# Attention with sink keys: the sinks of a head's four far query tiles in one transposition and one block-diagonal product

## The diff under test

The exponential writes the probabilities of all six tiles of a head to one tile in SBUF. After the last exponential of a head ScalarE drains and gathers the sink columns of the four far tiles into a [128 x 16] tile. TensorE transposes this once, ScalarE copies the [16 x 128] result out of PSUM, and one product with a [16 x 256] block diagonal of v's first 4 rows (from the host) is added to the outputs of the four far tiles in PSUM. The third transposition and the third product of each far tile go, and copies of transposed probabilities are at most 256 columns wide instead of 384. In ScalarE's order the copy of the transposed sinks stands between the exponential of step 6 (or 0) and the cast of q.

```diff
--- before.py
+++ after.py
@@ -16,7 +16,7 @@
 MASKED = -8.0e9
 
 
-def attention_then_two_moes(nc, qT, kT, v, mod_id, mod_bias, wg1, w1a, w2a, wg2, wg2T, w1b, w2b, out):
+def attention_then_two_moes(nc, qT, kT, v, v_first, mod_id, mod_bias, wg1, w1a, w2a, wg2, wg2T, w1b, w2b, out):
 
 
     HEADS, D, S = qT.shape
@@ -35,6 +35,7 @@
     WIN_PREV, SINK = P, 4
     SCALE = 1.0 / float(D) ** 0.5
     G = 2 * QB
+    FAR = QB - 2
     SB = 3
     HALF = 65536.0
     TRIES = [41, 40, 40, 41, 40, 40]
@@ -82,10 +83,8 @@
 
         masked_scores = [sb(f"masked{a}", [P, 2 * P + SINK]) for a in range(2)]
         neg_max = [sb(f"neg_max{a}", [P, 1]) for a in range(2)]
-        probs = [sb(f"probs{a}", [P, 2 * P + SINK]) for a in range(2)]
         prob_sum = [sb(f"prob_sum{a}", [P, QB]) for a in range(2)]
         probs_t = [sb(f"probs_t{a}", [P, 3 * P]) for a in range(2)]
-        v_sink = [sb(f"v_sink{a}", [P, D]) for a in range(2)]
         x_pair = sb("x_pair", [P, QB, P])
         x_pair_t = sb("x_pair_t", [P, QB // 2, P])
         wg1_sb = sb("wg1", [P, DC, E])
@@ -208,6 +207,10 @@
             kh = [sb_early(f"kh{a}", [P, QB, P + SINK], F32R) for a in range(2)]
             kl = [sb_early(f"kl{a}", [P, QB, P + SINK], F32R) for a in range(2)]
             v_sb = [sb_early(f"v{a}", [P, QB, D]) for a in range(2)]
+            probs = [sb_early(f"probs{a}", [P, QB, 2 * P + SINK]) for a in range(2)]
+            v_sink = [sb_early(f"v_sink{a}", [FAR * SINK, FAR * D]) for a in range(2)]
+            probs_sink = [sb_early(f"probs_sink{a}", [P, FAR * SINK]) for a in range(2)]
+            sinks_t = [sb_early(f"sinks_t{a}", [FAR * SINK, P]) for a in range(2)]
 
         w1h, w1l = sb("w1h", [P, DC, F], F32R), sb("w1l", [P, DC, F], F32R)
         w2h, w2l = sb("w2h", [P, FC, DM], F32R), sb("w2l", [P, FC, DM], F32R)
@@ -225,6 +228,7 @@
         probs_ps = bank[3:5]
         o_ps = bank[5:7]
         xg_ps = bank[7]
+        sinks_ps = bank[4][0:FAR * SINK, 384:512]
         h_ps = [bank[0], bank[1]]
         ht_ps = [bank[2], bank[3]]
         h2_ps, y2_ps = [bank[0], bank[1]], [bank[2], bank[3]]
@@ -257,6 +261,7 @@
         pt_ready = sem("pt_ready")
         pt_copied = [sem("pt_copied_even"), sem("pt_copied_odd")]
         pv_done = sem("pv_done")
+        sinks_taken, sinks_ready, sinks_copied, sinks_done = sem("sinks_taken"), sem("sinks_ready"), sem("sinks_copied"), sem("sinks_done")
         normed = sem("normed")
         x_stored = sem("x_stored")
         xt_ready = sem("xt_ready")
@@ -371,7 +376,7 @@
 
             def load_v(a, pair):
                 sp.dma_start(v_sb[a][:].rearrange("p t d -> p (t d)"), v[pair * 2 + a]).then_inc(v_loaded[a], 16)
-                sp.dma_start(v_sink[a][0:SINK], v[pair * 2 + a, 0:SINK, 0:D]).then_inc(v_loaded[a], 16)
+                sp.dma_start(v_sink[a][:], v_first[pair * 2 + a]).then_inc(v_loaded[a], 16)
 
             for a in range(2):
                 load_qk(a, 0)
@@ -398,7 +403,7 @@
 
             def load_next_v(n, a):
 
-                sp.wait_ge(pv_done, n * G + (a + 1) * QB + 2)
+                sp.wait_ge(sinks_done, n * 2 + a + 1)
                 load_v(a, n + 1)
 
             def load_beside(n, first, last):
@@ -464,8 +469,6 @@
             pool.memset(mask0[:], 0.0)
             pool.memset(mask1[:], 0.0)
             pool.memset(mask2[:], 0.0)
-            for a in range(2):
-                pool.memset(v_sink[a][:], 0.0)
             pool.memset(before[:], 1.0)
             pool.memset(ones[:], 1.0)
             pool.memset(zero[:], 0.0)
@@ -751,10 +754,12 @@
                 t = probs_ps[g % 2]
                 for c in range(min(i + 1, 2)):
                     at = c * (P + SINK)
-                    mm = pe.transpose(t[:, c * P:(c + 1) * P], probs[g % 2][:, at:at + P], ident[:])
-                if i >= 2:
-                    mm = pe.transpose(t[:, 2 * P:3 * P], probs[g % 2][:, P:2 * P], ident[:])
+                    mm = pe.transpose(t[:, c * P:(c + 1) * P], probs[g // QB % 2][:, i, at:at + P], ident[:])
                 mm.then_inc(pt_ready, 1)
+
+            def transpose_sinks(n, a):
+                pe.wait_ge(sinks_taken, n * 2 + a + 1)
+                pe.transpose(sinks_ps, probs_sink[a][:], ident[:]).then_inc(sinks_ready, 1)
 
             def outputs(n, g):
                 a, i = g // QB, g % QB
@@ -764,14 +769,18 @@
                     pe.wait_ge(normed, n * 2 + a + 1)
                 pe.wait_ge(pt_copied[g % 2], n * QB + g // 2 + 2)
                 o = o_ps[a][:, i * D:(i + 1) * D]
+                if i == QB - 1:
+                    transpose_sinks(n, a)
                 if i == 0:
-                    mm = pe.matmul(o, probs_t[g % 2][:, 0:P], v_sb[a][:, 0], start=True, stop=True)
+                    mm = pe.matmul(o, probs_t[g % 2][:, 0:P], v_sb[a][:, 0], start=True, stop=False)
                 else:
-                    pe.matmul(o, probs_t[g % 2][:, 0:P], v_sb[a][:, i - 1], start=True, stop=False)
-                    mm = pe.matmul(o, probs_t[g % 2][:, P:2 * P], v_sb[a][:, i], start=False, stop=i < 2)
-                if i >= 2:
-                    mm = pe.matmul(o, probs_t[g % 2][:, 2 * P:3 * P], v_sink[a][:], start=False, stop=True)
+                    pe.matmul(o, probs_t[g % 2][:, 0:P], v_sb[a][:, i - 1], start=False, stop=False)
+                    mm = pe.matmul(o, probs_t[g % 2][:, P:2 * P], v_sb[a][:, i], start=False, stop=False)
                 mm.then_inc(pv_done, 1)
+                if i == QB - 1:
+                    pe.wait_ge(sinks_copied, n * 2 + a + 1)
+                    pe.matmul(o_ps[a][:, 2 * D:QB * D], sinks_t[a][:], v_sink[a][:], start=False, stop=True
+                              ).then_inc(sinks_done, 1)
 
             def transpose_x(n, half):
 
@@ -1071,15 +1080,23 @@
                 act.wait_ge(pt_ready, n * G + g + 1)
                 if i == 0:
                     act.wait_ge(normed, n * 2 + g // QB + 1)
-                act.activation(probs[g % 2][:, 0:width(g)], masked_scores[g % 2][:, 0:width(g)], ACT.Exp,
+                act.activation(probs[a][:, i, 0:width(g)], masked_scores[g % 2][:, 0:width(g)], ACT.Exp,
                                bias=neg_max[g % 2][:], scale=-1.0, accum_out=prob_sum[a][:, i:i + 1]
                                ).then_inc(exp_done, 1)
+                if i == QB - 1:
+                    far = probs_sink[a][:].rearrange("p (i s) -> p i s", s=SINK)
+                    act.drain()
+                    act.copy(far, probs[a][:, 2:, P:P + SINK]).then_inc(sinks_taken, 1)
 
             def copy_probs(n, g):
                 act.wait_ge(pt_ready, n * G + g + 3)
                 act.wait_ge(pv_done, n * G + g + 1)
-                w = min(g % QB + 1, 3) * P
+                w = min(g % QB + 1, 2) * P
                 act.copy(probs_t[g % 2][:, 0:w], probs_ps[g % 2][:, 0:w]).then_inc(pt_copied[0], 1)
+
+            def copy_sinks(n, a):
+                act.wait_ge(sinks_ready, n * 2 + a + 1)
+                act.copy(sinks_t[a][:], sinks_ps).then_inc(sinks_copied, 1)
 
             def high_k(n, a):
                 act.wait_ge(qk_loaded[a], n * 64 + 64)
@@ -1100,6 +1117,8 @@
                     if g in (4, 10) and not last:
                         act.wait_ge(scores_ready, n * G + (g // QB + 1) * QB)
                         high_k(n + 1, g // QB)
+                    if g in (5, 11):
+                        copy_sinks(n, g // QB)
                     if g in (5, 11) and not last:
                         high_q(g // QB)
 
@@ -1287,7 +1306,7 @@
                 dve.drain()
                 dve.reciprocal(prob_sum[a][:], prob_sum[a][:])
                 dve.drain()
-                dve.wait_ge(pv_done, n * G + (a + 1) * QB + 2)
+                dve.wait_ge(sinks_done, n * 2 + a + 1)
 
                 dve.wait_ge(x_stored, n * 16 + 16)
                 dve.wait_ge(xt_ready, n * 2 + 3)
@@ -1745,6 +1764,8 @@
         "qT": np.ascontiguousarray(q.reshape(B * H, S, D).transpose(0, 2, 1)),
         "kT": np.ascontiguousarray(k.reshape(B * H, S, D).transpose(0, 2, 1)),
         "v_tiles": np.ascontiguousarray(v.reshape(B * H, S // P, P, D).transpose(0, 2, 1, 3)).reshape(B * H, P, S // P * D),
+        "v_first": np.ascontiguousarray(np.einsum("ij,hkd->hikjd", np.eye(S // 128 - 2, dtype=v.dtype),
+                                                  v.reshape(B * H, S, D)[:, 0:4])).reshape(B * H, (S // 128 - 2) * 4, -1),
         "mod_id": np.ascontiguousarray(mod_id.reshape(N // P, P).T).view(np.int32).reshape(P, N // P, 2),
         "mod_bias": np.ascontiguousarray(inputs["moe_modality_bias"]),
         "wg1": np.ascontiguousarray(inputs["moe_w_gate"]),
```

## What the kernel has to compute

```python
scores = scale * np.matmul(q, k.transpose(0, 1, 3, 2))
is_sink = pos[None, :] < int(n_sink)                  # n_sink = 4
rel = pos[:, None] - pos[None, :]
in_window = (rel >= 0) & (rel < int(window))          # window = 128
scores = np.where(is_sink | in_window, scores, -1000000000.0)
a = np.exp(scores - np.max(scores, axis=-1, keepdims=True))
a = a / (np.sum(a, axis=-1, keepdims=True) + 1e-09)
return np.matmul(a, v)
...
# x = attention's rows; then an MoE layer with gates, then one with a capacity of N // E
```

## The kernel as it stood

| what | value |
|---|---|
| time, median of three | 1041.88 us |
| the profiled execution: time, span | 1041.66 us, 1039.9 us |
| busy over the span: PE, DVE, POOL, ACT | 934.4, 590.9, 502.6, 460.0 us |
| 40 to 160 us (attention): PE, ACT, DVE, POOL busy | 114.89, 85.13, 83.30, 56.17 of 120 us |
| granted clock there | 1.00 |
| step 4 of two pairs in a row starts on PE | at 134.16 and 150.41 us |

### Its profile

One profiled execution on the slowest core, in us unless ns is written; L12 is line 12 of the kernel. 1 busy time (PEld: TensorE's weight loads), 2 busy tenths in 40 slices (PEclk: granted clock), 3 DMA queues, 4 the chain that ended last, 5 costly groups with the idle time before them and its releaser, 6 DMA issues.

```text
span 1039.9 us, 21517 instructions
## 1 busy us (share of the span) xinstructions
PE 934.4 (90%) x6502; PEld 809.8 (78%) x6503; DVE 590.9 (57%) x1893; ACT 460.0 (44%) x1019; POOL 502.6 (48%) x464
## 2 busy tenths in 40 slices
PE   5999999999659999999999995338999999999997
PEld 4998989989647888887888884237788888887996
DVE  3766677666655665556555573687555565552110
ACT  4777767777433333335333352014353443534531
POOL 8444544445025322225322225045686966869761
PEclk9999999999859999999999998557999999999999
DMA  6565555654365111115211110052533325333510
GB/s 141 136 157 144 146 145 135 157 144 116 119 220 172 43 51 41 41 44 171 68 47 45 41 41 32 4 193 82 194 139 114 121 102 198 135 113 122 195 48 31
DMA packets 56930, 114.02 MB, mean 110 GB/s; under 512 B 7616, under 2 KB 24128, under 8 KB 56896
## 3 DMA queue, kind: packets, MB, share of 16 engines
q1 hardware_dynamic: 47680, 86.19, 27.5%
q0 software_dynamic: 9216, 27.39, 7.7%
HBM read 93.52 MB, written 20.04 MB: 109 GB/s over the span
## 4 chain that ended last, share of the span: by engine, by line
PE 79%; issue 5%; DVE 4%; DVEq 3%; POOL 3%; DMA 3%; ACT 1%; POOLq 1%; ACTq 0%; SPq 0%
PE ps_bank L1015 5%; PE ps_bank L1031 5%; PE ps_bank L862 4%; PE ps_bank L864 4%; PE ps_bank L863 4%; PE ps_bank L881 4%; PE ps_bank L1033 4%; PE ps_bank L1032 4%; PE ps_bank L883 4%; PE ps_bank L882 4%; PE ps_bank L1017 4%; PE ps_bank L1016 4%; PE ps_bank L754 3%; PE ps_bank L743 3%; PE ps_bank L771 3%
## 5 line engine op out<-in xcount | busy, mean ns | idle before, releaser
L1498 DVE CUSTOM_DVE_ANT_0 sb_moved<-ps_bank,sb_gate_row 128x512 bf16<-128x512 f32 x208 | 131.0, 686 | 86.4 <-ACT ps_bank L1153 81.6
L1074 ACT ACTIVATE sb_probs<-sb_masked,sb_neg_max 128x260 f32<-128x260 f32 (+1 forms) x192 | 94.3, 491 | 67.0 <-DVE sb_neg_max L1274 60.9
L529 POOL TENSOR_TENSOR sb_kl<-sb_k_raw,sb_kh 128x768 fp32r<-128x768 f32 x32 | 58.6, 1832 | 120.6 <-ACT sb_kh L1087 120.4
L617 POOL TENSOR_TENSOR sb_w2l<-sb_w_raw,sb_w2h 128x1024 fp32r<-128x1024 f32 x44 | 105.9, 2422 | 7.1 <-ACT sb_w2h L1130 4.5
L670 POOL TENSOR_TENSOR sb_w1l<-sb_w_raw,sb_w1h 128x1024 fp32r<-128x1024 f32 x32 | 76.5, 2415 | 39.9 <-ACT sb_w1h L1125 39.7
L1274 DVE CUSTOM_DVE_ANT_0 sb_masked<-ps_bank,sb_mask 128x260 f32<-128x260 f32 (+1 forms) x192 | 75.7, 400 | 33.6 <-PE ps_bank L743 31.3
L1015 PE MATMUL ps_bank<-sb_xh,sb_w1h 128*128 128x384 f32 x256 | 92.0, 359 | 2.8 <-ACT sb_h L1198 2.3
L881 PE MATMUL ps_bank<-sb_w2h,sb_hh 128*128 128x512 f32 x208 | 85.7, 412 | 2.7 <-issue 2.7
L862 PE MATMUL ps_bank<-sb_w1h,sb_xh 128*128 128x512 f32 x208 | 85.2, 409 | 2.1 <-DVE sb_xl L1485 1.8
L1017 PE MATMUL ps_bank<-sb_xh,sb_w1l 128*128 128x384 f32 x256 | 86.8, 339 | 0.0
L1016 PE MATMUL ps_bank<-sb_xl,sb_w1h 128*128 128x384 f32 x256 | 86.7, 339 | 0.0
(11 more groups left out here) (310 smaller groups left out, 2465.2 us busy)
## 6 DMA issues: line engine op xcount, KB each, us to landing
sb_w_raw<-w1b SPq DMA_DIRECT2D x8, 2048.0 KB, 8.7
sb_w_raw<-w2b SPq DMA_DIRECT2D x8, 2048.0 KB, 11.0
sb_q_raw<-qT SPq DMA_DIRECT2D x64, 192.0 KB, 3.5
sb_k_raw<-kT SPq DMA_DIRECT2D x64, 192.0 KB, 3.6
sb_v<-v_tiles SPq DMA_DIRECT2D x32, 192.0 KB
x_rows<-sb_x_pair SPq DMA_DIRECT2D x16, 384.0 KB, 3.6
sb_w_raw<-w1a SPq DMA_DIRECT2D x3, 2048.0 KB, 9.0
sb_w_raw<-w2a SPq DMA_DIRECT2D x3, 2048.0 KB, 9.8
```

Source lines behind the costliest of these rows:

```text
L1498: dve.tensor_tensor_reduce(product_rows[:, x], y_shown[:], gate_row[:, x], 1.0, 0.0, ALU.mult, ALU.add, logits_sum[:, x:x + 1])
```

## Measured

New time over old: 1.0203, so slower.

The changed kernel takes 1061.76 us (median of four runs, 1059.07 to 1069.13) against 1041.79 us: ratio 1.0203, 95% interval 1.0152 to 1.0254. It is slower by about 20 us. The profiled execution took 1059.07 us, its span is 1057.4 us.

The account below looks back on a forecast made before the run. The prediction took attention as bound by TensorE most of the time, beside a fixed chain through GpSimd, with ScalarE's handoffs taking TensorE's saving back. About +0.3 us a pair, sixteen times, gave +5 us: 1046 us, range 1032 to 1057.

Parts of the forecast that it names:

- a chain from the cast of keys over GpSimd's subtractions and the normalization to step 4: After head 1's keys are cast: GpSimd's subtractions hold the normalization 1.52 us; TensorE's savings in these 6 us shorten nothing.
- the path by ScalarE's handoff of the sinks: Head 0, behind step 6's exponential: ScalarE waits for TensorE's sinks, copies about 0.26 us, then casts q and does step 7's exponential.
- By TensorE alone the pair would lose 1.56 us.: TensorE in attention: 2.64 us a pair removed from far tiles, 1.08 added; 25 us less for the kernel.
- 0.43 estimated from columns: TensorE, once per head: the new product of sinks, four times the old one's columns, estimated at 0.43 us.
- The handoffs add 0.3 us a pair.: Attention, ScalarE taking back TensorE's saving: about +0.3 us a pair, sixteen times, +5 us.
- 0.1 us left over at step 10: Head 0's delay at step 7, brought back by the thinner steps 8 and 9 only to +0.1 us at step 10.
- 0.3 of drain and gather: ScalarE at step 10: drain and gather, estimated at 0.3 us in all, delay the cast of keys that starts the fixed chain.
- Step 7 was forecast 0.58 us later: Head 0: with 0.2 us of gather delay and 0.1 of handoffs, step 7 starts near 139.05 instead of 138.47.
- The strongest way to the other side: Attention: handoffs hide behind existing waits, half of TensorE's 25 us survives, about 1030 us; faster by over 0.2% had 0.32.

## Afterwards

### Why the prediction had the direction right and the size and the cause wrong

**What was forecast.** The prediction said 1046 us (1032 to 1057): TensorE saves 1.56 us a pair of heads, but ScalarE's new handoffs of the sinks delay the cast of the next keys, which starts a chain that TensorE can't shorten, and a pair gets 0.3 us longer. Measured were 1061.76 us, outside of the range. Slower was forecast and slower it got, but not by the forecast way: that the direction came out is luck.

**The main cause: TensorE's clock.** (A pair is two heads in twelve steps, one tile of queries each; head 1 ends a pair, and its normalization falls into step 1 of the next.) At full clock a pair takes 16.25 us before and after, so the change costs nothing there. But the saved work leaves TensorE 2.92 us busy instead of 3.29 in the 4 us around head 1's normalization, and behind such a stretch its granted clock fell from 1.00 to 0.50 in three of the pairs, from about 68 to 85 us in one of them. These pairs took 22.48, 21.57 and 22.44 us: 17.7 us more, where the spans differ by 17.5. With five idle products put in TensorE's waits, and all else as changed, the clock stayed at 1.00 in all intervals between normalizations of head 1 and the kernel took 1043.68 us (median of ten; two took 1052, and the profiled one of these lost its time ahead of the first such interval), 1.0015 (0.9994 to 1.0037) of the kernel before. This is the step that failed: the prediction had no term for the clock. It stood at 1.00 in the kernel before, and was taken as given for a kernel in which this engine idles more. The runs of the changed kernel also differ by it (mean clock over the span 0.924 for 1059.07 us, 0.912 for 1069.13). The Trainium skill, "TensorE: Matmul & The Clock Gate", section "A second HAM failure mode: psum-queue depth-cycling", describes another kernel, one that cycles through PSUM banks, whose clock swings because TensorE pauses briefly and often. The trace agrees as to the pauses: from 64 to 68 us the longest single one was 0.43 us. Their releasers here were GpSimd, VectorE and ScalarE.

**What sets the pair's 16.25 us.** The prediction was right that there is a chain from the cast of keys over GpSimd's subtractions and the normalization to step 4 which TensorE can't shorten. It was wrong about the rest of the pair, which it left to TensorE and the handoffs. The chain closes to a loop, once for each head: cast of keys on ScalarE, about 4 us of subtractions on GpSimd, the first operation of the normalization, masking, exponential, transposition of the head's tile 4, its copy, the next cast of keys. In the kernel before the chain of waits named TensorE without a gap from 134.16 to 145.9 us, but two rows of its timeline show the loop in head 0 as well:

```profile
138.33 1.81 POOL L535 TENSOR_TENSOR sb_q_hl<-sb_q_raw,sb_q_hl 64x768 fp32r<-64x768 f32 x1 [0.16 <-issue]
...
139.93 0.24 DVE L1286 TENSOR_SCALAR sb_prob_sum<-sb_prob_sum 128x6 f32<-128x6 f32 x1
```

GpSimd ends at 140.14, VectorE's small operation at 140.17. In head 1 it takes 1.51 us and ends 0.03 us behind GpSimd too. Both paths took equally long, and the profile names one. This operation takes 0.16 us where GpSimd had finished, and up to 1.52 us where it hadn't; with GpSimd's subtraction cut to 1.00 us it took 0.52 us in head 1, and again ended 0.03 us behind it. The Trainium skill, "GPSIMD Engine Reference", section "Key points", says that GpSimd shares its SBUF interfaces with VectorE, with contention for VectorE's instructions in a 2-port mode or with two inputs from SBUF; the trace agrees that there is contention, and which kind this instruction is no run shows. The loop was shown by making it shorter: with GpSimd's subtraction for q over half of its columns (1.00 instead of 1.82 us) and nothing else changed, the pair went from 16.25 to 15.35 us and the kernel to 1028.47 us. Of these 0.90 us 0.82 are in the half of head 1, where the loop alone governs. In the half of head 0 it was 0.08: there the path by ScalarE's handoff of the sinks, which the prediction followed, takes 8.04 us where the loop takes 8.12.

**"By TensorE alone the pair would lose 1.56 us."** Too much by far. The product of 256 columns was mis-sized: 0.65 us of pace instead of the 0.43 estimated from columns, so that TensorE saves about 1.1 us a pair and not 1.56. And what it saves hardly counts. With the old sinks' work simply left out (2.64 us of TensorE's pace a pair, and nothing added) the pair took 15.80 us at full clock, 0.45 less. That is what of it lies in the loop: for each head one transposition of 0.11 us and a copy of 256 instead of 384 columns, 0.37 instead of 0.48 us. And that kernel too lost its gain to the clock: 1055.56 us.

**"The handoffs add 0.3 us a pair."** In the changed kernel it was 0. (The forecast's own terms, 0.1 us left over at step 10 and 0.3 of drain and gather, would make 0.4, and sixteen times 0.3 on 1041.88 is 1046.7 us; neither slip matters beside 20 us.) Step 7 was forecast 0.58 us later behind step 4 and came 0.35 later, which ends 0.08 us ahead of the loop. The gather (0.20 us, with its drain) was forecast to delay the cast of keys, but the shorter transposition and the narrower copy stand in the same place: from the transposition of step 10 to the cast it is 0.89 us (98.49 to 99.38) after and 0.96 (142.27 to 143.23) before. In head 0 this 0.07 goes to the q subtraction, which waits 0.25 instead of 0.16 us for a cast behind the handoff; in head 1 it goes between the start of GpSimd's work and the next step 4, 6.22 instead of 6.16 us. The balance is zero. When TensorE's old amount of work was put back as idle work beside the new, a pair took 17.04 us and the kernel 1055.22 us, at full clock: 0.79 us a pair, of which TensorE's own transposition and product of sinks in head 0 are 0.73.

**The strongest way to the other side**, half of TensorE's 25 us surviving at about 1030 us, asked for handoffs that hide. At full clock they did hide, but next to nothing of the 25 us was there to survive, since the loop sets the period.

**Open.** Why these three pairs fell and not the other ones, whose same 4 us show the same 2.92 us of work, no run shows; nor why the profiled execution with the idle products kept half pace at its start until past 33 us. That the clock falls behind too little work of TensorE is shown by filling its waits; which feature of these waits decides (their sum, their length or their place) isn't.

### What to carry to other kernels

Before work is taken off TensorE, look at its waits: if it isn't what sets the period, the saved time becomes idle time, and the granted clock can fall behind it and cost more than was saved (here 17.7 us in three stretches, for a saving of nothing). Cut the trace by the kernel's own period and compare length and clock of each piece; an average hides that twelve of fifteen pieces are no longer than before and three are longer by about a third. Where the chain of waits names one engine without a gap, ask also which operation on another engine ends always the same few hundredths behind a third one: two paths of equal length look like one.

### What the runs showed of the hardware

- The clock fell to 0.50 behind a stretch in which TensorE was busy for 2.92 of 4 us, with no pause over 0.43 us, and stayed there for about 17 us, although TensorE was busy for all of each 2 us at 0.50. The second fall of that trace lasted about 14 us, the third 17.
- Five useless products a pair made the changed kernel faster by 18 us (1043.68 against 1061.76 us, medians; the kernel before, run beside each, 1042.3 and 1041.79).
- Leaving work out made a kernel slower: 1055.56 us without the sinks' work against 1042.3 us with it, medians.
- At the start of a trace the clock column can say 1.00 while matmuls take the times of 0.50: 0.57 instead of 0.37 us for a product of 260 columns, until 33 us in the kernel with the idle products.
- VectorE's operation on 128x6 numbers took 0.16 us alone and up to 1.52 us beside GpSimd's subtraction, and ended 0.03 us behind it each time that it was held.
